# Splitting the attention-stage loads into small ones, each begun behind an event of TensorE's step

**Profiler page.** The page is one execution under the profiler, slowest core; times in us unless marked ns, Lnnn a source line. Parts: engine busy times, 40 slices in busy tenths (PEclk is TensorE's granted clock), DMA queues, the critical chain, the costliest instruction groups (busy, mean ns, idle before and its releaser), DMA issues.

```text
span 407.9 us, 9594 instructions
## 1 busy us (share of the span) xinstructions
PE 368.4 (90%) x3946; PEld 274.9 (67%) x3946; DVE 219.6 (54%) x464; ACT 185.5 (45%) x517; POOL 37.0 (9%) x71
## 2 busy tenths in 40 slices
PE   2888979788789979998899999999999999999995
PEld 1565647556556743335667888888888888888884
DVE  1677768777867566413876444444443444444442
ACT  1876557385575111014666434434344343434331
POOL 2313221130330100001120000000000000000000
PEclk9999989999989999999999999999999999999999
DMA  7969877895993999999900000101000010100001
GB/s 225 305 227 313 320 287 228 313 361 166 337 356 102 352 410 373 392 386 386 366 5 2 26 26 2 51 2 51 0 27 27 0 53 0 53 0 26 27 26 53
DMA packets 37884, 67.93 MB, mean 167 GB/s; under 512 B 4560, under 2 KB 15056, under 8 KB 37840
## 3 DMA queue, kind: packets, MB, share of 16 engines
q1 hardware_dynamic: 37840, 67.31, 46.4%
HBM read 62.85 MB, written 4.46 MB: 165 GB/s over the span
## 4 chain that ended last, share of the span: by engine, by line
PE 70%; DVE 8%; ACT 6%; issue 6%; DMA 5%; SPq 2%; POOL 0%; DVEq 0%; ACTq 0%; POOLq 0%
PE bank L661 14%; PE bank L662 14%; PE bank L663 14%; PE bank L379 4%; PE bank L356 4%; PE bank L636 4%; PE bank L366 3%; DMA w<-w 3%; PE bank L548 2%; PE bank L424 2%; ACT p_sb L679 2%; PE bank L576 2%; DMA v_sb<-v 2%; PE bank L390 1%; PE bank L469 1%
## 5 line engine op out<-in xcount | busy, mean ns | idle before, releaser
L661 PE MATMUL bank<-w_hi,h_hi 128*128 128x512 f32 x272 | 107.3, 394 | 0.7 <-DVE h_lo L1042 0.7
L662 PE MATMUL bank<-w_lo,h_hi 128*128 128x512 f32 x272 | 106.2, 391 | 0.0
L663 PE MATMUL bank<-w_hi,h_lo 128*128 128x512 f32 x272 | 106.1, 390 | 0.0
L781 ACT ACTIVATE relu_sb<-bank 128x512 f32<-128x512 f32 (+1 forms) x72 | 41.2, 573 | 105.3 <-PE bank L636 105.3
L1040 DVE CAST h_hi<-sq_sb 128x512 fp32r<-128x512 f32 (+1 forms) x72 | 29.6, 412 | 103.7 <-ACT sq_sb L785 103.7
L663 PEld LDWEIGHTS bank<-w_hi,h_lo 128*128 128x128 f32 x272 | 51.1, 188 | 11.1
L661 PEld LDWEIGHTS bank<-w_hi,h_hi 128*128 128x128 f32 x272 | 51.1, 188 | 9.7 <-DVE h_lo L1042 1.2
L662 PEld LDWEIGHTS bank<-w_lo,h_hi 128*128 128x128 f32 x272 | 51.4, 189 | 8.0
L679 ACT ACTIVATE p_sb<-p_sb,stat 128x128 f32<-128x128 f32 x128 | 49.7, 391 | 14.5 <-DVE stat L807 14.5
L1042 DVE TENSOR_TENSOR h_lo<-sq_sb,h_hi 128x512 fp32r<-128x512 f32 (+1 forms) x72 | 47.8, 663 | 2.5
L785 ACT ACTIVATE sq_sb<-relu_sb 128x512 f32<-128x512 f32 (+1 forms) x72 | 43.8, 608 | 2.3
(11 more groups left out here) (137 smaller groups left out, 367.8 us busy)
## 6 DMA issues: line engine op xcount, KB each, us to landing
w<-w SPq DMA_DIRECT2D x10, 2048.0 KB, 11.7
v_sb<-v SPq DMA_DIRECT2D x16, 640.0 KB, 6.4
w<-w SPq DMA_DIRECT2D x20, 512.0 KB, 11.3
k_sb<-kT SPq DMA_DIRECT2D x16, 336.0 KB, 5.4
y<-y_sb SPq DMA_DIRECT2D x17, 256.0 KB, 2.0
q_sb<-qT SPq DMA_DIRECT2D x16, 256.0 KB, 5.5
w_in<-w_in SPq DMA_DIRECT2D x4, 1024.0 KB, 14.2
w_raw<-w_out SPq DMA_DIRECT2D x4, 1024.0 KB, 14.3
```

The source lines that it names most:

```text
L661: pe.matmul(y[:], hh, wh, start=(f == 0), stop=False, skip_group_check=True)
L662: pe.matmul(y[:], hh, wl, start=False, stop=False, skip_group_check=True)
L663: ins = pe.matmul(y[:], hl, wh, start=False, stop=(f == 15), skip_group_check=True)
L781: act.activation(relu_sb[j % 2][:, 0:2 * w], bank[4 + j % 3][:, 0:2 * w], ACT.Relu).then_inc(s_relu, 1)
```

**Starting point.**

- time, median of 2 runs: 411.41 us (408.72 to 414.11)
- the profiled execution, its own time: 409.66 us
- the profiled execution, its span: 407.9 us
- TensorE matmuls busy: 368.4 us, 90%
- VectorE / ScalarE / GpSimd busy: 54% / 45% / 9%
- bytes moved by DMA: 67.93 MB
- chain that ended last: TensorE 70%, VectorE 8%, ScalarE 6%, issue 6%, DMA 5%

**Computes.**

```python
# attention: batch 4, heads 8, 512 local and 32 global tokens, head_dim 64
s_g = scale * q_g @ k_all.T;  out_g = softmax(s_g) @ v_all            # global queries see everything
s_ll = where(abs(i - j) <= 32, scale * q_l @ k_l.T, -1e9)             # local queries: a window
s_l = concat([scale * q_l @ k_g.T, s_ll]);  out_l = softmax(s_l) @ concat([v_g, v_l])
x = concat([out_g, out_l])  # as 2304 tokens x 512
# soft mixture of 8 experts, 4 slots each, hidden width 1024
logits = x @ phi                                                       # phi 512 x 32
slot_in = softmax(logits, over tokens).T @ x
slot_out[e] = relu(slot_in[e] @ w1[e]) @ w2[e]                         # w1, w2: 2 MB per expert each
x = softmax(logits, over slots) @ slot_out
# feed-forward
y = relu(x @ w_in) ** 2 @ w_out                                        # 512 x 2048, 2048 x 512
```

**Patch.** SyncE's loop over the units is replaced. Three units of keys and queries and two of values are requested at the start. Then each step of TensorE is followed: behind its first transposes the keys and queries of unit `step + 3`, behind `pv` and behind the second transposes a quarter (0.5 MB) of a weight each, and then the values of unit `step + 1`. The weights' first waits in TensorE count four parts where there was one load. The buffers, the bytes and the work of the other engines stay as they were.

```diff
+            def quarter_weight(n):
+                p, i = pieces[n // 4], n % 4
+                rows = slice(i, i + 1) if p[0] == "w1" else slice(2 * i, 2 * i + 2)
+                n_rows = 128 if p[0] == "w1" else 256
+                sp.dma_start(w_sb[p][:, rows, :], t[p[0]][p[1]][n_rows * i:n_rows * i + n_rows, :]
+                             .rearrange("(c p) f -> p c f", p=128)).then_inc(l_w[p], 16)
+
             sp.dma_start(mask[:], t["mask"]).then_inc(l_mask, 16)
             sp.dma_start(ident[:], t["ident"]).then_inc(l_const, 16)
-            for u in range(NU + 2):
-                if u < NU:
-                    queries_keys(u)
-                if u == 1:
-                    sp.dma_start(fold[:], t["fold"]).then_inc(l_late, 16)
-                    sp.dma_start(phi[:], t["phi"].rearrange("(c p) s -> p c s", p=128)).then_inc(l_late, 16)
-                if (i := turn_of(u, 4, 2, NEARLY)) is not None:
-                    weight(pieces[i])
-                if 1 <= u <= NU:
-                    values(u - 1)
+            queries_keys(0)
+            queries_keys(1)
+            values(0)
+            sp.dma_start(fold[:], t["fold"]).then_inc(l_late, 16)
+            sp.dma_start(phi[:], t["phi"].rearrange("(c p) s -> p c s", p=128)).then_inc(l_late, 16)
+            queries_keys(2)
+            values(1)
+            for step in range(NU):
+                sp.wait_ge(s_tr, 2 * step + 1)
+                if step + 3 < NU:
+                    queries_keys(step + 3)
+                if 1 <= step <= 2 * NEARLY:
+                    sp.wait_ge(s_pv, step)
+                    quarter_weight(2 * step - 2)
+                    sp.wait_ge(s_tr, 2 * step + 2)
+                    quarter_weight(2 * step - 1)
+                if 1 <= step < NU - 1:
+                    values(step + 1)
...
-                                pe.wait_ge(l_w[p], 16 * {pieces[8]: 2, pieces[11]: NC}.get(p, 1))
+                                pe.wait_ge(l_w[p], 16 * {pieces[8]: 2, pieces[9]: 1, pieces[10]: 1}.get(p, 4))
...
-                            pe.wait_ge(l_w[p], 16)
+                            pe.wait_ge(l_w[p], 16 if p == pieces[7] else 64)
```

**Predicted.** TensorE was taken to set the pace in attention, the first 136 us. A bit under half of 11.8 us of pauses and 3 us of low clock would go: 411.4 - 6.5 = 404.9 us; predicted 405, 8 in 10 between 397 and 412.

**Outcome.** New time over old: 1.029, so slower.

The changed kernel takes 421.28 us (median of 11 runs, 417.7 to 423.48), the kernel before 409.37 us in the same comparison (10 runs, 406.11 to 414.11). The ratio is 1.029, 95% interval 1.025 to 1.034: it is slower.

A forecast was written before the change was run, and what follows sets the result against it.

The forecast's parts named there:

- 411.4 - 6.5: Whole kernel: time before less the gain expected in the sixteen attention steps, giving 404.9 us.
- values come late in a few: Rival in attention: values behind transposes and two weight parts, 1 us pauses in all steps; about 415 us, no own chance.
- the chance of 0.07: Whole kernel: chance given to the changed kernel being slower by over 2%.
- The gain term: Attention: a bit under half of 11.8 us of pauses and 3 us of low clock goes, 6.5 us.
- clock part: Attention: two stretches at granted clock 0.5 for some 3 us, costing about 1.5 us each; part of this goes.
- the backlog that an instruction load meets: Attention: transfers queued ahead of TensorE's instructions, falling from some 12 us to 2 or 3 once loads are split.
- 11.8 us of pauses: Attention: "issue" idle time inside TensorE's matmul runs, read as instructions waiting behind queued transfers.
- three pauses in the chain: Attention: pauses of 2.75, 1.67 and 2.35 us in or ending stretches of wholly busy transfer engines; two stretches precede half clock.
- The tail: Stretch behind attention, transfers at share 1.0: starts from attention's last events and moves with them, so the gain arrives whole.

**Why the prediction was wrong.**

The forecast was 405 us, a gain of 6.5 us; measured were 421.28 us, a loss of 12 us.

**The main cause, which the forecast did not have: values that begin too late, and GpSimd's order, which lets the next keys wait for them.** In each step the changed kernel asks for the values only behind TensorE's second transposes and two 0.5 MB weight parts, and for those of even units a step later than before (unit 2 at 24.9 us, 11.3 us before). GpSimd completes the values of unit `u - 2` before it scales the keys of unit `u`, so keys that are long in memory stay unscaled, and TensorE's scores stand still: 10.7 us of idle time ahead of a unit's first scores, against 0.3 us before, each piece ending 0.85 us after the start of a scaling. With GpSimd's order alone changed, keys first, and every load asked for as in the changed kernel, the kernel took 409.45 us, 0.996 of before (0.989 to 1.003). With the values alone asked for in pairs as before it took 410.38 us, 1.006 (1.000 to 1.011). The same GpSimd order in the kernel before gave nothing (411.34 us, 1.010, 0.996 to 1.025), so it is the change's loss that it takes away.

**The step that failed: the sum "411.4 - 6.5" has no term for the later values.** The forecast took the later begin of the values at nothing and left it to a rival, "values come late in a few" steps, together with short pauses in all steps, at 415 us. As idle time on transfers it had found only some 2 us in the kernel before, and it did not follow the values to the engine that completes them. GpSimd's in-order program ties each unit's keys to values two units older. The runs show 10.7 us of waiting there in place of 0.3, and a loss of 12 us that goes when the order on GpSimd is turned round. The rival got the direction, but its price was too low, and it was not the case that got the chance of 0.07: 415 us is within 2% of the time before, and 0.07 was given to anything above that. A small wait in the kernel before says that the margin was enough there, not that it survives a load that begins up to 13.6 us later.

**The gain term failed too, in its clock part.** The forecast let the backlog that an instruction load meets fall from some 12 us to 2 or 3, and took a bit under half of 11.8 us of pauses and of 3 us of low clock away, 6.5 us together. Most pauses do come with the weights' traffic: with the seven weights moved behind attention, 3.5 us of 11.8 stayed, and attention became 10.4 us shorter, in one execution. In the profiled executions the pauses, without the waits for keys, fell much as forecast, from 11.4 to 6.9 us. The three variants of the changed kernel (keys first on GpSimd, values in pairs, odd steps' values first) show 10, 7.1 and 7.4 us, the two kernels with the loads at their old place (keys first on GpSimd, weights in quarters) 15.1 and 10.3 us, all single executions. But the time at half clock rose from 6.8 to 27.3 us, and 20.4 of these follow the pauses that are left. The longest of them stands ahead of the last 20 products of one unit; the kernel before pauses at the same instruction, and no less pause is left there after the change. Before:

```profile
91.17 2.35 issue
93.52 0.53 PE bank L379 x20
```

and in the changed kernel:

```profile
97.18 2.88 issue
100.06 0.85 PE bank L397 x20
```

No gain is left in the time even without the main cause: with the keys first on GpSimd and all loads split as forecast, 0.996 of before (0.989 to 1.003), where 6.5 us less would be 0.984. With the weight loads alone in quarters, at their old place, the kernel took 411.76 us, 1.012 of before (1.001 to 1.024). The Trainium skill (Runtime: NRT & Kernel Launch, Instruction fetch mechanics) says that instructions come in 16 KiB blocks over a queue of the sequencer's own and that crossing a block is mostly hidden. The profile page of the kernel before agrees with the size (31 packets, 0.51 MB, on the instruction queue). If the pauses are such crossings, which no run shows directly, their cost is not hidden here while the weights pass (11.8 us against 3.5 us without them).

**A reading of the forecast was wrong in a detail.** Of its three pauses in the chain (2.75, 1.67 and 2.35 us) only the first is followed by the half clock. The other low stretch, from 119.5 us, follows a pause of 1.05 us at 118.23 us.

**The clock carries a part of the loss.** By all runs' clocks and spans the median time at the lower level is 14.3 us before and 28.0 us after. Within each of seven kernels, over 82 runs together, a run with 1 us more at the lower level was on average 0.40 us longer; it is 0.28 us over the 60 runs that lie within 1.5% of the fastest of their kernel. By that the 13.7 us more are worth some 4 to 5.5 us of the 12, and the idle time the rest. This is an estimate from how the runs scatter; no run changed the clock alone.

**What was right.** The tail moved with attention as forecast: from the first gathering of slot sums to the end 261.1 us before and 261.4 us after. The whole difference arrived at the end, only with the other sign. That the pauses would fall by a bit under half also came out, but the time did not follow it.

**What stays open.** With the odd steps' values ahead of the weight parts the kernel took 415.87 us, 1.014 (1.008 to 1.020); 4.2 us of idle time then came from the even steps' values, still behind the weight parts. How the loss divides between "a step later" and "behind 1 MB" isn't settled. Nor is it why the pauses inside the products brought the clock down in the changed kernel (behind 1.76, 1.95 and 2.88 us), when one of 2.35 us before did not. And one pause, of 1.76 us at 134.48 us in the changed kernel, lasts while the transfer engines are at a share of 0.08 (134 to 136 us), so traffic doesn't explain all of it.

**What to carry to other kernels.**

Before a load is put behind an event, follow every in-order engine that touches its data and ask what else stands behind it in that engine's program: here a copy of values held back keys that had landed long before. What is needed soonest goes ahead of the bulk that is needed much later: with the values asked for in pairs as before, the change cost 0.6% instead of 2.9%. Fewer pauses need not mean less time: here they fell from 11.4 to 6.9 us, while the time at half clock behind them grew.

**What the runs showed of the hardware that was not expected.**

- The profile calls idle time "issue" for two different things here: a wait for GpSimd's scaling, seen only by its constant 0.85 us to the matmul behind it, and pauses of which most go away with the weights' traffic (11.8 to 3.5 us). A piece inside a unit's run of matmuls is of the second kind; for one ahead of a run, GpSimd's timeline decides.
- Pauses of the second kind stand at fixed instructions, and only their length changes. Ahead of the last 20 products of one unit, after 540 recorded matmuls of this line, the pause was 2.35 us before, 2.88 in the changed kernel, 2.02 with the keys first on GpSimd and 2.94 with the odd steps' values first.
- Idle time and clock don't follow one another closely: with 6.1 us of unexplained idle time before the scores the mean clock was 0.989, with 0.3 us it was 0.970. Both are single executions. In the changed kernel a pause of 1.76 us was followed by the half clock and one of 2.31 us was not.
- Runs of one kernel scatter by 10 us and more with the granted clock (the kernel before: 404.3 to 414.5 us over all comparisons), so a change of 1% needs many runs here.
